# Attention and two expert layers on one core: q and k of two heads turned together and stacked by DMA, a third of the probability splits moved to Pool

**Trace summary.** How to read it: one execution, slowest core, us unless ns; L and a number is a source line. 1 busy time by engine, 2 the same in 40 slices (tenths; PEclk the granted TensorE clock), 3 DMA queues, 4 the chain that set the end, 5 groups by cost and what they waited for, 6 DMA issues and landing times.

```text
span 767.4 us, 13754 instructions
## 1 busy us (share of the span) xinstructions
PE 733.0 (96%) x4210; PEld 645.1 (84%) x4213; DVE 518.9 (68%) x1051; ACT 404.0 (53%) x816; POOL 147.1 (19%) x194
## 2 busy tenths in 40 slices
PE   8999999999999998399999999999999999999995
PEld 6889999999999997189889899788888888888884
DVE  4899999999999996881114422466666666676663
ACT  5888888888888885141215222333343333343331
POOL 5222222223222210330111124410003400020002
PEclk9999999999999999689999999999999999999999
DMA  6742222121222500591111112200001100010001
GB/s 195 201 141 53 87 63 94 51 85 51 87 76 91 170 22 1 170 348 53 55 55 55 41 52 71 83 0 0 0 1 61 50 0 0 1 56 0 0 0 55
DMA packets 35673, 51.28 MB, mean 67 GB/s; under 512 B 14864, under 2 KB 21056, under 8 KB 35136
## 3 DMA queue, kind: packets, MB, share of 16 engines
q1 hardware_dynamic: 30224, 36.74, 15.1%
q0 software_dynamic: 3408, 10.55, 4.4%
q10 hardware_dynamic: 2016, 3.67, 1.3%
HBM read 34.18 MB, written 16.78 MB: 66 GB/s over the span
## 4 chain that ended last, share of the span: by engine, by line
PE 79%; DVE 9%; issue 6%; ACT 4%; DMA 1%; POOL 0%; ACTq 0%; DVEq 0%; POOLq 0%; SPq 0%
PE bank L745 6%; PE bank L930 6%; PE bank L920 6%; PE bank L921 6%; PE bank L922 6%; PE bank L931 5%; PE bank L932 5%; PE bank L849 4%; PE bank L850 4%; PE bank L851 4%; PE bank L875 3%; PE bank L760 3%; PE bank L871 3%; PE bank L873 3%; PE bank L762 3%
## 5 line engine op out<-in xcount | busy, mean ns | idle before, releaser
L1223 DVE TENSOR_TENSOR pt_lo<-bank,pt_hi 128x384 fp32r<-128x384 f32 x192 | 99.5, 546 | 4.4 <-ACT pt_hi L1004 2.6
L1209 DVE TENSOR_REDUCE rmin<-bank 128x1 f32<-128x768 f32 x96 | 91.9, 957 | 5.2 <-PE bank L735 2.7
L994 ACT ACTIVATE probs<-bank,rbias,rscale 128x768 f32<-128x768 f32 x96 | 94.6, 986 | 0.3
L745 PE MATMUL bank<-cst,probs 128*128 128x128 f32 x576 | 89.7, 282 | 4.7 <-DVE pt_lo L1223 1.8
L1004 ACT ACTIVATE pt_hi<-bank 128x384 fp32r<-128x384 f32 x192 | 84.3, 487 | 5.0 <-PE bank L745 4.9
L1502 DVE SCALAR_TENSOR_TENSOR ht_lo<-bank,ht_hi 128x512 fp32r<-128x512 f32 x28 | 19.0, 690 | 99.5 <-ACT ht_hi L1084 99.5
L1105 ACT ACTIVATE wi_hi<-ff_raw 128x512 fp32r (+1 forms) x48 | 30.4, 632 | 92.9 <-PE bank L922 91.9
L745 PEld LDWEIGHTS bank<-cst,probs 128*128 128x128 f32 x576 | 63.1, 141 | 17.9 <-issue 5.9
L920 PE MATMUL bank<-x_hi,wi_hi 128*128 128x512 f32 (+1 forms) x196 | 75.8, 387 | 0.7 <-DVE x_lo L1534 0.7
L930 PE MATMUL bank<-wo_hi,g_hi 128*128 128x512 f32 x192 | 75.1, 391 | 1.3 <-DVE g_lo L1553 1.3
L921 PE MATMUL bank<-x_lo,wi_hi 128*128 128x512 f32 (+1 forms) x196 | 75.4, 385 | 0.0
(11 more groups left out here) (222 smaller groups left out, 1616.7 us busy)
## 6 DMA issues: line engine op xcount, KB each, us to landing
w_raw<-in_moe_w SPq DMA_DIRECT2D x8, 1024.0 KB, 7.8
y_slots<-zeros SPq DMA_DIRECT2D x13, 512.0 KB, 3.7
ff_raw<-in_moe_w_in SPq DMA_DIRECT2D x4, 1024.0 KB, 7.7
ff_raw<-in_moe_w_out SPq DMA_DIRECT2D x4, 1024.0 KB, 7.9
y_slots<-y_sb ACTq DMA_DIRECT2D x14, 256.0 KB, 2.1
q_raw<-in_q SPq DMA_DIRECT2D x16, 192.0 KB, 2.4
k_raw<-in_k SPq DMA_DIRECT2D x16, 192.0 KB, 2.5
v_raw<-in_v SPq DMA_DIRECT2D x16, 192.0 KB, 2.4
```

The costliest lines, as they stand in the source:

```text
L745: mm = pe.transpose(lane_of(s, hf + 1)[:, t * P:t * P + P], probs[:, (s - 2) % 3, kt * P:kt * P + P], C["ident"])
L1223: dve.tensor_tensor(pt_lo[part], lane_of(s + 2, hf + 1).rearrange("p (k c) -> p k c", k=HT), pt_hi[part], ALU.subtract).then_inc(pt_ready, 1)
```

**Timings so far.**

| | before |
|---|---|
| time, median of 3 runs | 768.1 us (766.8 to 769.23) |
| span of the profiled execution | 767.4 us |
| PE, DVE, ACT, POOL busy in the whole span | 733.0, 518.9, 404.0, 147.1 us |
| one head in the steady part of attention (73.09 to 90.97 us) | 17.88 us: DVE 17.25, PE 17.70, ACT 15.68, POOL 4.80 busy |
| first scores, last matmul of `values` | 13.54 us, 305.01 us |

**Task.**

```python
q_bits = (einsum('bhsd,dk->bhsk', q, proj) > 0)     # q, k, v: 2 x 8 heads, 768 x 64; proj: 64 x 6
k_bits = (einsum('bhsd,dk->bhsk', k, proj) > 0)
mask   = q_bucket[:, :, :, None] == k_bucket[:, :, None, :]     # all six bits equal
scores = where(mask, q @ k.T / sqrt(64), -1e9)
attn   = exp(scores - max) / (sum + 1e-9)
x      = (attn @ v), heads side by side: 1536 x 512
x      = gate * relu(x @ w1[e]) @ w2[e]             # e: the best of 8 experts, by x @ w_gate + modality bias
out    = prelu(x @ w_in) @ w_out                    # 512 -> 2048 -> 512
```

**Modification.**

- q and k of a pair of heads are loaded side by side (`[P, QT, 2, HD]`) and transposed raw, in fp32, 128 columns at once: three transposes a half for both heads. ACT writes the high part from PSUM (`q_hi`, `k_hi`), DVE the low part from PSUM minus the high part (`q_lo`, `k_lo`).
- The features are three matmuls a half (`w_q`, `w_q2`, `w_k`, `w_k2`) for both heads, thresholded by one DVE instruction over 128 partitions into `q_feat`, `k_feat`.
- SP stacks `aq`, `bq`, `ak`, `bk` by DMA copies inside SBUF, each 64 partitions by 768 columns (192 KB): six for q, six for k, two for each kind of features, 16 per pair. Buffers are double over pairs.
- One unit per step instead of up to two, always in `lane[0]`; the transposed halves always go to `lane[1]` and `lane[2]`.
- Of the six half tiles of three steps, the second halves of the first two are copied raw by ACT into `p_raw` and split by POOL; DVE splits the other four.
- `rscale` and `rbias` are one instruction (`raffine`), behind the first `pt_lo`.
- The loops of attention are written out; the 8 MB of `ff_raw` are loaded behind the first expert's weights instead of during attention (the new buffers lie where `ff_raw` does).

```diff
-        KIND_HALF = [(0, 0), (0, 1), (2, 0), (1, 0), (2, 1), (1, 1), (3, 0), (4, 1), (3, 1), (4, 0)]
-        TURNED_BY = [None, None, 0, None, 1, None, 3, 5, 5, 3]
-        DVE_BEFORE = [sum(kind in (2, 4) for kind, _ in KIND_HALF[:u]) for u in range(UNITS + 1)]
-        FIRST, SECOND = [1, 3, 5, 6, 8, 0], [2, 4, "fold", 7, 9, "fold"]
+        UNIT = [("k", 0), ("k", 1), "fold", ("fq", 0), ("fq", 1), "fold",
+                ("fk", 0), ("fk", 1), "fold", ("q", 0), ("q", 1), "fold"]
+        AHEAD = {"q": 2, "k": 1, "fq": 1, "fk": 1}
+        FIRST_UNITS = [(kind, hf, 0) for kind in ("q", "k", "fq", "fk") for hf in range(2)] + [("q", 0, 1), ("q", 1, 1)]
...
+        def on_pool(m, hf):
+            return hf == 1 and m % 3 < 2
...
+            def stack_q(pair):
+                par = pair % 2
+                sp.wait_ge(qk_lo_done, turned_no("q", 1, pair) + 1)
+                if pair >= 2:
+                    sp.wait_ge(score_made, 2 * QT * (pair - 1))
+                sp.dma_start(aq[TOP, par, 0].bitcast(F32), q_hi[TOP].bitcast(F32)).then_inc(q_stacked, 16)
+                sp.dma_start(aq[BOT, par, 0].bitcast(F32), q_lo[TOP].bitcast(F32)).then_inc(q_stacked, 16)
+                sp.dma_start(bq[TOP, par, 0].bitcast(F32), q_hi[TOP].bitcast(F32)).then_inc(q_stacked, 16)
+                sp.dma_start(aq[TOP, par, 1].bitcast(F32), q_lo[BOT].bitcast(F32)).then_inc(q_stacked, 16)
+                sp.dma_start(aq[BOT, par, 1].bitcast(F32), q_hi[BOT].bitcast(F32)).then_inc(q_stacked, 16)
+                sp.dma_start(bq[BOT, par, 1].bitcast(F32), q_hi[BOT].bitcast(F32)).then_inc(q_stacked, 16)
+                if pair + 1 < PAIRS:
+                    load_q(pair + 1)
...
+            def stack_feats(kind, pair):
+                dst, src, landed = {"fq": (bq, q_feat, qf_stacked), "fk": (bk, k_feat, kf_stacked)}[kind]
+                sp.wait_ge(feat_done, feat_no(kind, 1, pair) + 1)
+                sp.dma_start(dst[BOT, pair % 2, 0].bitcast(F32), src[BOT].bitcast(F32)).then_inc(landed, 16)
+                sp.dma_start(dst[TOP, pair % 2, 1].bitcast(F32), src[TOP].bitcast(F32)).then_inc(landed, 16)
...
-            load_qk(0, 0)
+            load_q(0)
             sp.dma_start(cst[:, 0:N_EARLY], consts[:, 0:N_EARLY]).then_inc(cst_in, 16)
+            load_k(0)
             for hf in range(2):
                 sp.dma_start(proj_raw[hf * HD:hf * HD + HD, :], proj).then_inc(proj_in, 16)
-            load_qk(1, 1)
+            load_v(0)
+            stack_q(0)
             sp.dma_start(cst[:, N_EARLY:N_CONST], consts[:, N_EARLY:N_CONST]).then_inc(rest_in, 16)
-            load_v(0, 0)
-            load_v(1, 1)
-            load_qk(2, 0)
-            load_qk(3, 1)
-            load_ff(0)
-            load_v(2, 0)
-            load_ff(1)
-            load_qk(4, 0)
-            load_ff(2)
-            load_v(3, 1)
-            load_ff(3)
-            load_qk(5, 1)
-            load_ff(4)
-            load_v(4, 0)
-            load_ff(5)
+            stack_k(0)
+            stack_feats("fq", 0)
+            stack_feats("fk", 0)
+            load_v(1)
+            stack_q(1)
             sp.wait_ge(zeros_set, 2)
...
+            for j in range(PAIRS):
+                if j + 1 < PAIRS:
+                    stack_k(j + 1)
+                if 2 * j + 2 < BH:
+                    load_v(2 * j + 2)
+                if j + 1 < PAIRS:
+                    stack_feats("fq", j + 1)
+                if j:
+                    store_x(j - 1)
+                    sp.wait_ge(x_stored, 16 * j)
+                if j + 1 < PAIRS:
+                    stack_feats("fk", j + 1)
+                if 2 * j + 3 < BH:
+                    load_v(2 * j + 3)
+                for i in range(2 * j, min(2 * j + 2, NBMAX)):
+                    zero_block(i)
+                if j + 2 < PAIRS:
+                    stack_q(j + 2)
+            store_x(PAIRS - 1)
...
             load_expert(0)
+            for part in range(2 * KD):
+                load_ff(part)
...
+            def turned(m):
+                r, buf, t = raw_no(m), (m // 3) % 2, m % 3
+                part = (slice(None), buf, slice(HT, QT), slice(t * P, t * P + P))
+                pool.wait_ge(p_raw_done, r + 1)
+                pool.tensor_copy(pt_hi[part], p_raw[:, r % RAWS]).then_inc(pool_hi_done, 1)
+                pool.wait_ge(pool_hi_done, r + 1)
+                pool.tensor_tensor(pt_lo[part], p_raw[:, r % RAWS], pt_hi[part], ALU.subtract
+                                   ).then_inc(pool_ready, 1)
...
-                if kind < 2:
-                    src, turn = ((q_split, minus_r), (k_split, ident_r))[kind]
-                    for t in range(HT):
-                        mm = pe.matmul(p_ps[:, t * P:t * P + P], src[:, hf * HT + t, :], turn[:],
-                                       start=True, stop=True)
-                elif kind == 2:
-                    pe.matmul(p_ps, sel_bq[:], aq[:, par, cols], start=True, stop=False)
-                    mm = pe.matmul(p_ps, sel_bq2[:], aq[:, par, cols], start=False, stop=True)
-                elif kind == 3:
-                    mm = pe.matmul(p_ps, sel_ak[:], rk[:, cols], start=True, stop=True)
-                else:
-                    pe.matmul(p_ps, sel_bk[:], rk[:, cols], start=True, stop=False)
-                    mm = pe.matmul(p_ps, sel_bk2[:], rk[:, cols], start=False, stop=True)
...
+            def turn_raw(kind, hf, pair, p_ps):
+                raw, landed = (q_raw, q_in) if kind == "q" else (k_raw, k_in)
+                pe.wait_ge(landed, 32 * (pair + 1))
+                for t in range(HT):
+                    mm = pe.transpose(p_ps[:, t * P:t * P + P], raw[:, hf * HT + t].rearrange("p h d -> p (h d)"), C["ident"])
+                mm.then_inc(qk_turned, 1)
+            def feats(kind, hf, pair, p_ps):
+                hi, lo, w, w2 = (q_hi, q_lo, w_q, w_q2) if kind == "fq" else (k_hi, k_lo, w_k, w_k2)
                 cols = slice(hf * HALF, hf * HALF + HALF)
+                pe.wait_ge(qk_lo_done, turned_no(kind[1], hf, pair) + 1)
+                pe.matmul(p_ps, w[:], hi[:, cols], start=True, stop=False)
+                pe.matmul(p_ps, w[:], lo[:, cols], start=False, stop=False)
+                pe.matmul(p_ps, w2[:], hi[:, cols], start=False, stop=True).then_inc(feat_made, 1)
...
+                if s == 0:
+                    pe.wait_ge(q_stacked, 16 * STACK_HALVES * (j + 1))
+                    pe.wait_ge(k_stacked, 16 * STACK_HALVES * (j + 1))
+                    pe.wait_ge(qf_stacked, 32 * (j + 1))
+                    pe.wait_ge(kf_stacked, 32 * (j + 1))
...
+                if third == 1:
+                    pe.wait_ge(pt_ready, dve_lows(3 * half + 2, 1))
+                    pe.wait_ge(pool_ready, 2 * half + 2)
...
+                if on_pool(m, hf):
+                    r = raw_no(m)
+                    if r >= RAWS:
+                        act.wait_ge(pool_ready, r - RAWS + 1)
+                    act.activation(p_raw[:, r % RAWS], src, ACT.Copy).then_inc(p_raw_done, 1)
...
-                dve.tensor_scalar(rscale[:, col], rmin[:, col], MISS / 2, -1.0, ALU.is_lt, ALU.mult)
+                dve.scalar_tensor_tensor(raffine[:, col, :], rmin[:, col, 1:2].broadcast_to([P, 2]), MISS / 2,
+                                         rmin[:, col, :], ALU.is_lt, ALU.mult).then_inc(rbias_done, 1)
...
+            def low(unit, p_ps):
+                kind, at, pair = unit
+                cols = slice(at * HALF, at * HALF + HALF)
+                if kind == "q":
+                    dve.wait_ge(qk_hi_done, turned_no(kind, at, pair) + 1)
+                    dve.scalar_tensor_tensor(q_lo[:, cols], p_ps, -SCALE, q_hi[:, cols], ALU.mult, ALU.subtract
+                                             ).then_inc(qk_lo_done, 1)
+                elif kind == "k":
+                    dve.wait_ge(qk_hi_done, turned_no(kind, at, pair) + 1)
+                    dve.tensor_tensor(k_lo[:, cols], p_ps, k_hi[:, cols], ALU.subtract).then_inc(qk_lo_done, 1)
+                else:
+                    dst, of, side, landed = {"fq": (q_feat, 0, ALU.is_ge, qf_stacked),
+                                             "fk": (k_feat, 1, ALU.is_le, kf_stacked)}[kind]
+                    dve.wait_ge(feat_made, feat_no(kind, at, pair) + 1)
+                    if pair:
+                        dve.wait_ge(landed, 32 * pair)
+                    dve.tensor_scalar(dst[:, cols], p_ps, 0.0, C["bits"][:, of:of + 1], side, ALU.mult
+                                      ).then_inc(feat_done, 1)
...
+                if n < STEPS:
+                    maxima(n)
+                if half is not None:
+                    row_sums(half)
+                if 0 <= n - 2 < STEPS:
+                    turned(n - 2, 0)
+                if n < STEPS:
+                    row_scale(n)
+                if half is not None:
+                    inverses(half)
+                if 0 <= n - 2 < STEPS and not on_pool(n - 2, 1):
+                    turned(n - 2, 1)
```

(6 more changed lines are left out.)

637 lines of the change are left out of this document (245 added, 392 removed).

**Predicted.** DVE was taken to bound attention at 2.95 of 2.98 us per step. From 768.1 us, 24.1 us came off for attention (20.0 steady steps, 4.1 last pair) and 10 were added for the start: 754.0 us, range 740 to 769.

**After the run.** The kernel now needs 2.5% less time.

The changed kernel takes 749.14 us (median of 4 runs, 747.75 to 749.43); the kernel before took 767.45 us on the same chip (765.49 to 769.23). The ratio is 0.9754, with a 95% interval from 0.9734 to 0.9774: 2.5% faster. The forecast was 754.0 us, range 740 to 769. The total came out close partly by luck: two terms were wrong in opposite directions, as the sum over the stretches shows. The attention steps gave 11.6 us more than forecast and the start cost 4.6 us more.

What follows compares the result with a forecast made beforehand.

Steps and rivals of the forecast that it cites:

- DVE is the bound: Attention steps of the kernel before: DVE fills 2.95 of 2.98 us, including 0.185 us waiting behind POOL; PE second at 2.77.
- DVE after: 2.55 us: Attention step after the change: DVE's work of 2.30 us plus 0.25 us of `raffine` waiting behind POOL.
- PE after: 2.56 us: Attention step after the change: PE's 2.09 us stays, plus 0.47 us per step for preparing the next pair.
- So I add the last head's 0.17 us: Attention step after: with PE and DVE about equal, 0.17 us over the load is lost, giving 2.73 us per step.
- The last pair: End of attention, without preparations of a following pair: 32.9 us before, 28.8 us after, 4.1 us gained.
- The rival with both engines at their load: Attention: PE and DVE both reach 2.56 us per step, start costs 6 us, 735 us in all; chance 0.13.
- The start: Before the first scores: they wait for all 16 copies, coming at 23.5 us, 10 us later than before (5 to 12).
- the same four slow steps would only be moved: Start: if the faster rate of 384-column matmuls comes about 10 us later too, the first four steps stay slow.
- Costed at nothing: Steady-part copies (16 x 0.78 = 12.5 us per pair), `ff_raw` loaded behind the first expert, written-out loops: no cost.
- POOL did not stop DVE: Rival in attention: `raffine` waits 0.68 us behind POOL's subtraction, DVE needs 2.98 us, 776 us in all; chance 0.12.
- The prediction's mark that a long `raffine` ends with POOL's subtraction: Sign in attention's steady part: `raffine` averages some 0.3 to 0.5 us and, when long, ends with POOL's subtraction.
- Copies did not bind the pairs: Rival in attention: at 2.4 us per copy, none overlapped, a pair takes about 49 us, near 870 us; chance 0.03.

Runs made afterwards that it cites:

- e10: Kernel before with `rscale` and `rbias` behind the first `pt_lo` instead of ahead of it: 764.77 us, ratio 0.9963.
- e14: Kernel before with one selection matmul of two left out in the `bq` and `bk` units: 762.92 us, ratio 0.9942.
- e13: e9 with its three PSUM banks passed round four slots a step, as in the kernel before: 759.56 us, ratio 0.9903.
- e12: DVE alone, reference's computation left out: subtraction and threshold over 128 partitions take 0.99 us, with the threshold over 64 partitions 1.21 us.
- e9: Changed kernel with `raffine` straight behind the reduction and all probability splits on DVE: 745.8 us, ratio 0.971.
- e1: Changed kernel with all probability splits on DVE, none on POOL: 746.25 us, ratio 0.9716.
- e8: Changed kernel with `raffine` straight behind the reduction, splits on POOL kept: 747.59 us, ratio 0.9732.
- e4: Transfers alone, reference's computation left out: twelve 192 KB copies over 64 partitions take 13.1 us, six of 384 KB over 128 take 7.5 us.
- e2: Changed kernel with `raffine` made by two instructions of one input tile and a per-partition scalar each: 747.98 us, ratio 0.9738.
- e5: Changed kernel with head 0's copies first, semaphores per head, and pair 1's q turned in the first two steps: 743.18 us, ratio 0.9683.
- e11: Changed kernel with no splits on POOL and head 0's eight copies ahead of the next pair's loads, projection first: 739.32 us, ratio 0.9644.

**Why the prediction came out as it did.**

**"DVE is the bound" failed.** The sum 2.95 of 2.98 us was close to the step for the wrong reason. 0.146 us less waiting on DVE gave 0.044 us (e10); two thirds of a matmul less on PE, 0.117 us, gave 0.05 to 0.06 us (e14); rotating banks alone cost 0.125 us per step in a kernel that otherwise runs at PE's load (e13). The step before was held by a closed chain, in part: DVE's last read of a unit frees the bank for PE's transposes, these feed the splits on ACT and DVE, behind which the next unit's read stands. PE's load was 2.77 us by the prediction's count; the waits between engines added some 0.2 us.

**"DVE after: 2.55 us" was too high.** The wait of `raffine` was sized well (0.195 us measured, 0.25 taken), but the prices were not: by e12 a split is 0.46 us (0.525 taken), a wide feature unit 0.53 us (0.65 taken), the reduction 0.86 us (0.99 taken). Even with every split on DVE these prices give an estimate of 0.86 + 0.07 + 2 x 0.46 + 8/12 x 0.53 + 0.15 = 2.35 us, below PE. That is why POOL's help was worth nothing. (With `raffine` straight behind the reduction, as in e9, it is 0.13 us more and still below.)

**"PE after: 2.56 us" held**, and it is the step: 2.557 to 2.578 us in e1, e8, e9 and the changed kernel. **"So I add the last head's 0.17 us" is the term that failed**: 2.73 us forecast, 2.578 measured, 80 x 0.15 = 12 us. The 0.17 us over the fuller engine was read from the last head of the kernel before, which had the rotating banks; the changed kernel does not. The last pair shows the same loss without preparations: steps 84 to 95 take 26.81 us in e13, which has the rotating banks, and 24.73 us in e9, 0.19 us per step. The rival with both engines at their load (0.13) named the reason, the transposes' own banks, and had the right step; its start of 6 us was far off, and with it its 735 us.

**The start was mis-sized**, 14.6 us instead of 10. First scores came at 32.38 us instead of 23.5, and the text's own mark of failure, 30 us, was passed. A copy over 64 partitions costs 0.92 us, not 0.78 (e4): 21.5 x 0.14 = 3.0 us. The first copy was issued at 8.79 us, not about 7: 1.8 us. The remaining 4 us fit no single term: from first issue to first scores it is 23.6 us for 21.5 transfers, 1.1 us each. The last copy landed 7.46 us after its issue, where 2.4 us was taken; the next pair's six copies are issued in that time and share full DMA engines (share 1.09). At step 4 only 14.6 of the 18.8 us were left, so the guess that the same four slow steps would only be moved did not hold either: they took 8.44 us instead of 12.65. The matmuls of 384 columns last 0.52 us from 32.84 to 35.40 us and 0.34 us from 36.65 us on; in the kernel before they are slow from 14.00 to 21.44 us. The granted clock does not tell the two apart: in 20 to 35 us, while PE mostly waited, it was 0.50, the lower of its two levels, and before it was 1.00 in the same kind of matmuls:

```profile
14.00:28.00 14.00, 12.37 (x53) 11.17 (x53) 9.58 (x26) 9.05 (x20) 8.35 (x12) 1.00 0.85 227
```

Why the rate of these matmuls changes stays open.

**The last pair** was right in size (3.4 us of 4.1).

**Costed at nothing and confirmed.** PE shows no wait for a copy at the turn of a pair. The weights of the last stage behind the first expert cost nothing: the stages behind attention are equal within 0.5 us.

**The rivals.** POOL did not stop DVE: the longest `raffine` was 633 ns, and the price of that wait is what e2 and e1 show, 0.016 and 0.018 us per step. The prediction's mark that a long `raffine` ends with POOL's subtraction did not come true. Of the 62 over 200 ns, 48 end with POOL's cast of a raw half, and 14, the longest, with the subtraction of v's split. A pair of the first kind, from the timelines of DVE and POOL:

```profile
85.54 0.37 DVE L1171 SCALAR_TENSOR_TENSOR raffine<-rmin 128x2 f32<-128x2 f32 x1
85.40 0.51 POOL L538 CAST pt_hi<-p_raw 128x384 fp32r<-128x384 f32 x1 [2.96 <-ACT p_raw L979]
```

So it is the order, as the prediction's own argument against this rival had it: behind the first `pt_lo`, `raffine` meets the cast of half a microsecond and not the subtraction of 1.01 us. In e8, which has it ahead of `pt_lo`, the longest is 1009 ns. Copies did not bind the pairs.

**Left open.** The single effects seen (0.04 us by DVE's shorter wait, some 0.1 us for the 0.21 us of PE work at e14's rate, 0.125 us by the banks) add up to about 0.27 of the 0.40 us per step, if they may be added at all: each was measured in another kernel. Two candidates for the rest were not put back alone in the full kernel. One is the cheaper form of the units on DVE (0.14 us per step as an estimate from e12, four units in six steps). The other is ACT: its busy time fell from 2.61 to 2.14 us per step, and e13 keeps the lower value.

**What to carry to other kernels.**

When two engines are within some 10% of each other and of the step, read the chain that ended last before naming a bound. If it changes engine all the time, look for the buffer that closes the loop: giving the tile that is read late a bank of its own was worth more here (0.125 us per step) than moving a third of the splits to another engine (nothing). Price an operation from the distance of starts in the form and neighbourhood that it will have, and carry over from a stretch ("0.17 us above the load") only what the change leaves in place. When preparation moves to DMA, the steady part may hide it wholly while the start pays for each transfer ahead of the first use: split its semaphores by head and put the copies that are needed first ahead of the next loads (6.0 us in e5, 6.9 us in e11), but give the source of late copies a second buffer or expect the next pair to wait for them. That last advice is argued from e11's wait and was not run.

**What the hardware showed that was not expected.**

- DVE: neighbouring instructions over 128 partitions overlap (0.46 us apart at 0.54 us each), while one over partitions 64 to 127 with the same rows, among neighbours over all 128, overlaps with neither of them, 0.21 us more for the pair (e12). Whether it is the width or the first partition was not separated.
- A load that writes SBUF in pieces of 256 bytes, with gaps for the other head between them, runs at 182 to 241 GB/s and takes as long as a copy over 64 partitions (13.1 us for twelve); in pieces of 1536 bytes it takes 9.5 us and reaches 348 to 362 GB/s (e4).
- SP's issues of the 64-partition copies start 0.54 to 0.64 us apart in the changed kernel where nothing holds them up, against an issue of 0.42 us for a load in the kernel before. The same two loads of q take SP 1.36 us at 0.72 us, and 2.30 us at 13.07 us, behind six copies.
